# Attention, mixture of experts and channel mix in one kernel: value products of the windowed attention with the values stationary, two heads on the column halves, and the result turned back

### Which function is being tuned?

```python
scores = scale * np.matmul(q, k.transpose(0, 1, 3, 2))
keep = is_global | is_local
bias = -slopes[:, None, None] * dist[None, :, :]
scores = np.where(keep, scores + bias[None], -1000000000.0)
scores = scores - np.max(scores, axis=-1, keepdims=True)
a = np.exp(scores)
a = a / (np.sum(a, axis=-1, keepdims=True) + 1e-09)
return np.matmul(a, v).astype(np.float32)
```

### What does the change do?

The value products exchange their operands: the values (64 columns of one head) are loaded as weights, the turned probabilities stream through, and the result comes out with the head's dimensions on partitions 0 to 63 or 64 to 127, one head on each column half of the array. The result has tokens along its columns, so after each block of three steps ScalarE copies it to SBUF (`set_pv_t`), TensorE turns it back into `bank_t[:, 0]` (`turn_pv`), and VectorE divides from there. `bank_t[:, 0]` is also where pieces of q and k are turned; both wait for each other, and the steps at which q and k are turned are moved. ScalarE's copy of a piece of q or k now stands behind the exponentials of its step. Declarations of the buffer and two semaphores are left out here.

```diff
                 for hh in range(2):
                     nc.scalar.activation(window_bias(hp, hh), dist_w, ACT.Copy, scale=slopes[:, 2 * hp + hh:2 * hp + hh + 1]).then_inc(bias_set, 1)
 
+            def set_pv_t(q):
+                act.wait_ge(pv_done, 2 * CH * (q + 1))
+                if q >= 2:
+                    act.wait_ge(pv_turned, q - 1)
+                nc.scalar.activation(pv_t[:, q % 2, :], bank_c[:, q % 2, 0:CT], ACT.Copy).then_inc(pv_t_set, 1)
+
             def windowed_heads(hp):
                 for s in range(PAIRS):
+                    g = hp * PAIRS + s
                     cols = win_cols(s % QT)
+                    for q in range(HALVES):
+                        if set_step(q) == g:
+                            set_pv_t(q)
+                    for hh in range(2):
+                        exp_unit(hp * UNITS + 2 * s + hh, 2 * s + hh, cols, prob_w[:, g % 3, hh, 0:cols])
                     if s in TURN_SECOND:
                         set_qk_t(hp, 1, TURN_SECOND[s])
                     if s in TURN_NEXT and hp < HP - 1:
                         set_qk_t(hp + 1, 0, TURN_NEXT[s])
-                    for hh in range(2):
-                        exp_unit(hp * UNITS + 2 * s + hh, 2 * s + hh, cols, prob_w[:, (hp * PAIRS + s) % 3, hh, 0:cols])
                     if s in (1, 4):
                         fill_zeros(hp, s // 3)
                     if s == 6 and hp < HP - 1:
...
                 set_bias(0)
                 for hp in range(HP):
                     windowed_heads(hp)
+                for q in range(HALVES - 2, HALVES):
+                    set_pv_t(q)
             with act.Else():
                 with act.Fori(0, HP - 1) as hp:
                     dense_pair(hp, False)
...
 
             base = [0]
 
-            def finish_block(hp, kb, chain):
+            def finish_block(hp, kb, chain, src):
 
                 tile = kb * CH
                 cols = slice(kb * QT, (kb + 1) * QT)
-                dve.wait_ge(pv_done, hp * UNITS + (kb + 1) * QT)
                 ts(row_rec[:, cols], row_sum[:, cols], 1e-9, None, ALU.add).then_inc(dve_chain, 1)
                 dve.wait_ge(dve_chain, chain + 2 * kb + 1)
                 nc.vector.reciprocal(row_rec[:, cols], row_rec[:, cols]).then_inc(dve_chain, 1)
                 dve.wait_ge(dve_chain, chain + 2 * kb + 2)
                 tt(x_tok[:, tile:tile + CH, bass.ds(hp * P, P)].rearrange("p i (h d) -> p i h d", h=2),
-                   bank_c[:, kb % 2, 0:CH * P].rearrange("p (i h d) -> p i h d", i=CH, h=2),
+                   src[:, 0:CH * P].rearrange("p (i h d) -> p i h d", i=CH, h=2),
                    row_rec[:, cols].rearrange("p (i h o) -> p i h o", h=2, o=1).to_broadcast([P, CH, 2, DH]), ALU.mult).then_inc(block_done, 1)
 
             def set_probs_t(g):
...
 
             def window_block(q):
 
-                finish_block(q // BLOCKS, q % BLOCKS, base[0] + q // BLOCKS * (2 * BLOCKS))
+                dve.wait_ge(pv_turned, q + 1)
+                finish_block(q // BLOCKS, q % BLOCKS, base[0] + q // BLOCKS * (2 * BLOCKS), bank_t[:, 0, :])
 
             def window_pass():
                 for g in range(HP * PAIRS):
...
                     for hh in range(2):
                         bias_unit(2 * s + hh, prob_w[:, g % 3, hh, 0:cols], score_bank(g, hh)[:, 0:cols],
                                   window_bias(hp, hh)[:, dist_col(s % QT):dist_col(s % QT) + cols])
-                    if g % CH == 0 and g >= 2 * CH:
-                        window_block(g // CH - 2)
+                    for q in range(HALVES):
+                        if back_step(q) == g:
+                            window_block(q)
                 for g in range(HP * PAIRS - LAG_T, HP * PAIRS):
                     set_probs_t(g)
                 for q in range(HP * BLOCKS - 2, HP * BLOCKS):
...
                         dve.wait_ge(pv_done, n0 + c)
                     nc.vector.tensor_copy(prob_t, bank_b[:, 0:2, 0:SCORE_W]).then_inc(probs_t_set, 1)
                     if c % QT == QT - 1:
-                        finish_block(hp, c // QT, chain)
+                        dve.wait_ge(pv_done, n0 + c + 1)
+                        finish_block(hp, c // QT, chain, bank_c[:, c // QT % 2, :])
 
             fits = dve.value_load(windowed[0:1, 0:1], min_val=0, max_val=1)
             before = linked[0]
...
             def values(g):
                 b, i = g // QT % B, g % QT
                 cols = win_cols(i)
-                block_starts(g // PAIRS, 2 * (g % PAIRS))
+                q = g // CH
+                if i == 0:
+                    pe.wait_ge(v_got[b], g // PAIRS * (2 * 3 * 16) + 2 * 3 * 16)
+                if g % CH == 0 and q >= 2:
+                    pe.wait_ge(pv_t_set, q - 1)
                 pe.wait_ge(probs_t_set, g + 1)
-                for hh in range(2):
-                    d = slice(hh * DH, (hh + 1) * DH)
+                heads = [slice(hh * DH, (hh + 1) * DH) for hh in range(2)]
+                out_t = [bank_c[d, q % 2, i % CH * P:(i % CH + 1) * P] for d in heads]
+                if i > 0:
+                    for hh, d in enumerate(heads):
+                        mm(out_t[hh], v_back[:, b, i - 1, d], prob_t_w[:, g % 2, hh * cols:hh * cols + P], start=True, stop=False)
+                for hh, d in enumerate(heads):
                     own = (hh + 1) * cols - P
-                    if i > 0:
-                        mm(pv_bank(hh, i), prob_t_w[:, g % 2, hh * cols:hh * cols + P], v_back[:, b, i - 1, d], start=True, stop=False)
-                    last = mm(pv_bank(hh, i), prob_t_w[:, g % 2, own:own + P], v_in[:, b, i, d], start=i == 0, stop=True)
+                    last = mm(out_t[hh], v_in[:, b, i, d], prob_t_w[:, g % 2, own:own + P], start=i == 0, stop=True)
                 last.then_inc(pv_done, 2)
 
+            def turn_pv(q):
+
+                pe.wait_ge(pv_t_set, q + 1)
+                pe.wait_ge(qk_t_set, turns_before(back_step(q)))
+                if q >= 1:
+                    pe.wait_ge(block_done, q)
+                for n in range(CH):
+                    last = nc.tensor.transpose(bank_t[:, 0, n * P:(n + 1) * P], pv_t[:, q % 2, n * P:(n + 1) * P], ident[:, :])
+                last.then_inc(pv_turned, 1)
+
             def window_pass():
-                for g in range(HP * PAIRS + LAG_PV):
+                for g in range(back_step(HALVES - 1) + 1):
                     hp, s = g // PAIRS, g % PAIRS
                     if g < HP * PAIRS:
                         if s % QT == 0:
...
                         if g >= 2:
                             pe.wait_ge(scores_biased, 2 * g - 2)
                         scores(g)
+                    for q in range(HALVES):
+                        if back_step(q) == g:
+                            turn_pv(q)
+                    if 0 <= g - LAG_T < HP * PAIRS:
+                        turn_probs(g - LAG_T)
+                    if g < HP * PAIRS:
                         for turns, before, h, b in ((TURN_SECOND, 4, hp, 1), (TURN_NEXT, 8, hp + 1, 0)):
                             if s in turns and h < HP:
                                 pe.wait_ge(qk_t_set, hp * (4 * B) + before + turns[s])
+                                for q in range(HALVES):
+                                    if back_step(q) == g - 1:
+                                        pe.wait_ge(block_done, q + 1)
                                 turn_qk(h, b, turns[s])
-                    if 0 <= g - LAG_T < HP * PAIRS:
-                        turn_probs(g - LAG_T)
-                    if g >= LAG_PV:
+                    if 0 <= g - LAG_PV < HP * PAIRS:
                         values(g - LAG_PV)
 
             def dense_pair(hp, last):
```

More of the change, by code:

```diff
@@ L98, in attention_moe_mix @@
         row_rec = sb("row_rec", [P, UNITS])
+        pv_t = sb("pv_t", [P, 2, CH * P])
         region_at = nc.sbuf_base
@@ L278, in attention_moe_mix @@
         block_done = sem("block_done")
+        pv_t_set = sem("pv_t_set")
+        pv_turned = sem("pv_turned")
         small_in = sem("small_in")
@@ L411, in attention_moe_mix, with set_step, back_step, turns_before @@
         prob_bank = bank_b[:, 0, :]
-        TURN_SECOND = {2: 0, 3: 1, 4: 2, 5: 3}
-        TURN_NEXT = {7: 0, 8: 1, 9: 2, 10: 3}
+        TURN_SECOND = {0: 0, 2: 1, 3: 2, 5: 3}
+        TURN_NEXT = {6: 0, 8: 1, 9: 2, 11: 3}
+        HALVES = HP * BLOCKS
+        def set_step(q):
+            return CH * q + 2 * CH
+        def back_step(q):
+            return CH * q + 2 * CH + 1
+        def turns_before(g):
+            hp, s = g // PAIRS, g % PAIRS
+            n = sum(t < s for t in TURN_SECOND) + sum(t < s for t in TURN_NEXT) + 4
+            return min(hp * (4 * B) + n, HP * 4 * B)
         def x_bank(j):
```

### What does the profiler show before the change?

How to read it: one execution, slowest core, us unless ns; L and a number is a source line. 1 busy time by engine, 2 the same in 40 slices (tenths; PEclk the granted TensorE clock), 3 DMA queues, 4 the chain that set the end, 5 groups by cost and what they waited for, 6 DMA issues and landing times.

```text
span 580.5 us, 9323 instructions
## 1 busy us (share of the span) xinstructions
PE 541.1 (93%) x2990; PEld 454.7 (78%) x2991; DVE 333.8 (58%) x612; ACT 259.4 (45%) x548; POOL 168.6 (29%) x178
## 2 busy tenths in 40 slices
PE   8899999987879999999999999946899999999997
PEld 7777888862868888787778778846888988988986
DVE  3588767844762225573973961275437837837782
ACT  3556676521041226373765832365435434434420
POOL 5074005100360002240432420066515315315300
PEclk9899999989679999999999999967899999999999
DMA  9999698910138214755694848143000100100101
GB/s 156 316 262 248 145 235 251 355 37 0 71 148 305 94 36 133 246 180 200 248 321 159 302 159 267 57 123 106 0 1 1 54 0 0 54 0 0 55 2 54
DMA packets 76067, 78.06 MB, mean 134 GB/s; under 512 B 51248, under 2 KB 51264, under 8 KB 76032
## 3 DMA queue, kind: packets, MB, share of 16 engines
q1 hardware_dynamic: 65664, 54.01, 31.6%
q10 hardware_dynamic: 6960, 12.85, 6.9%
q0 software_dynamic: 3408, 10.77, 5.3%
HBM read 58.48 MB, written 19.14 MB: 134 GB/s over the span
## 4 chain that ended last, share of the span: by engine, by line
PE 69%; DVE 8%; issue 6%; ACT 5%; POOL 5%; DMA 2%; SPq 2%; DVEq 1%; ACTq 0%; POOLq 0%
PE bank_a L1451 7%; PE bank_a L1453 7%; PE bank_a L1452 7%; PE bank_c L1451 5%; PE bank_c L1453 5%; PE bank_c L1452 5%; PE bank_b L1452 4%; PE bank_b L1451 4%; PE bank_b L1453 4%; PE bank_b L1324 4%; PE bank_c L1338 3%; DVE w_lo L1143 3%; ACT w_hi L767 3%; PE bank_c L1337 2%; POOL x_tok L638 2%
## 5 line engine op out<-in xcount | busy, mean ns | idle before, releaser
L1143 DVE TENSOR_TENSOR w_lo<-mix_w,w_hi 128x1024 fp32r<-128x1024 f32 x44 | 67.4, 1576 | 3.1 <-ACT w_hi L767 3.1
L767 ACT ACTIVATE w_hi<-mix_w 128x1024 fp32r<-128x1024 f32 x56 | 55.9, 1056 | 24.5 <-DVEq L1136 15.7
L699 ACT ACTIVATE region<-region,neg_max 128x256 f32<-128x256 f32 (+1 forms) x96 | 46.3, 483 | 36.6 <-DVE neg_max L945 36.6
L1451 PE MATMUL bank_a<-w_hi,xe_hi 128*128 128x512 f32 x128 | 52.9, 413 | 4.2 <-DVE xe_lo L1147 4.2
L1451 PE MATMUL bank_c<-w_hi,hid_hi 128*128 128x512 f32 x128 | 53.1, 415 | 0.0
L1451 PE MATMUL bank_a<-x_hi,mix_w_hi 128*128 128x384 f32 x128 | 45.7, 357 | 6.6 <-POOL x_lo L646 4.6
L1453 PE MATMUL bank_a<-w_hi,xe_lo 128*128 128x512 f32 x128 | 51.3, 401 | 0.0
L1452 PE MATMUL bank_a<-w_lo,xe_hi 128*128 128x512 f32 x128 | 51.2, 400 | 0.0
L1453 PE MATMUL bank_c<-w_hi,hid_lo 128*128 128x512 f32 x128 | 50.4, 394 | 0.0
L1452 PE MATMUL bank_c<-w_lo,hid_hi 128*128 128x512 f32 x128 | 50.3, 393 | 0.0
L1158 DVE TENSOR_TENSOR hid_lo<-bank_b,hid_hi 128x512 fp32r<-128x512 f32 x32 | 22.1, 691 | 44.5 <-ACT hid_hi L807 25.3
(11 more groups left out here) (241 smaller groups left out, 1301.7 us busy)
## 6 DMA issues: line engine op xcount, KB each, us to landing
mix_w<-in_moe_w SPq DMA_DIRECT2D x64, 512.0 KB, 5.7
x_sorted<-zeros ACTq DMA_DIRECT2D x4, 1536.0 KB, 6.8
region<-x_sorted ACTq DMA_DIRECT2D x17, 256.0 KB, 3.5
y_sorted<-region POOLq DMA_DIRECT2D x16, 256.0 KB, 2.8
region<-in_q SPq DMA_DIRECT2D x16, 192.0 KB, 5.0
region<-in_k SPq DMA_DIRECT2D x16, 192.0 KB, 5.2
region<-in_v SPq DMA_DIRECT2D x16, 192.0 KB, 4.2
out<-region SPq DMA_DIRECT2D x12, 256.0 KB, 2.0
```

The lines of the kernel that those rows point to most:

```text
L699: nc.scalar.activation(src, src, ACT.Exp, bias=neg_max[:, c:c + 1], scale=-1.0, accum_out=row_sum[:, c:c + 1]).then_inc(probs_ready, 1)
L767: nc.scalar.activation(w_hi[s][:, piece(n)], raw[:, piece(n)], ACT.Copy).then_inc(w_hi_split, 1)
L1143: tt(w_lo[s][:, piece(n)], raw[:, piece(n)], w_hi[s][:, piece(n)], ALU.subtract).then_inc(w_split[n], 1)
L1451: mm(out, lhs[0], rhs[0], start=first, stop=False)
```

### How fast was the old version?

| what | value |
|---|---|
| time, median of 3 runs (lowest, highest) | 579.47 us (579.3, 581.51) |
| the profiled execution: its own time, its span | 582.1 us, 580.5 us |
| PE, PEld busy, share of the span | 541.1 us (93%), 454.7 us (78%) |
| DVE, ACT, POOL busy | 333.8 (58%), 259.4 (45%), 168.6 (29%) |
| 60 to 90 us (inside the windowed pass): PE, DVE, ACT busy | 30.00, 21.56, 20.44 us |
| granted TensorE clock from 60 to 90 us | 1.00 |

### What was predicted before the run?

TensorE's own order of work was taken to bound the windowed pass. Three steps lose 1.5 + 0.4 and win 0.75 to 1.2, about 1 us worse in some 13 groups, plus 1 in the tail: 14 us, so 593 us (574 to 604).

### Did it help?

The edit cost 6.8% of the run time.

| kernel | median | runs |
|---|---|---|
| before | 580.21 us | 579.3 to 581.51 (4) |
| changed | 620.16 us | 617.54 to 621.9 (4) |

The ratio is 1.068 (95% interval 1.063 to 1.073): 39.95 us slower. The profiled execution of the changed kernel has a span of 619.7 us, 39.2 more than before. The last division of the windowed pass ends at 158.76 + 0.56 = 159.32 us; before it ended at 120.66 + 0.56 = 121.22 us. So 38.1 of the 39.2 us arise in the pass.

The account below looks back on a forecast made before the run.

Parts of the forecast that it names:

- The column halves overlap: Value products of a windowed-pass step: if the two heads overlap on column halves, 0.45 to 0.6 us instead of 0.84.
- Both waits that the prediction named: TensorE, every three steps: turn back waits 0.9 us for ScalarE's q/k copy; next q/k turn waits 0.6 for VectorE's division.
- The tail: Tail of the windowed pass: 1 us more, added to the loss of the some 13 three-step groups.
- Three steps lose 1.5 + 0.4 and win 0.75 to 1.2: Windowed pass: two waits (1.5 us) and turn back (0.4) against shorter products; about 1 us worse per three steps.
- The turn back: TensorE's three transposes of the product block, claimed to cost about 0.4 us in three steps.
- the win: Shorter value products on TensorE: 0.25 to 0.4 us a step less, 0.75 to 1.2 in three steps.
- The counter-case of the prediction: Windowed pass: TensorE's order absorbs both waits, 10 us won, so 570 us; chance of faster 0.22.

### Why was the prediction right in its direction and wrong in its size?

The prediction was 593 us with a range of 574 to 604; the change took the kernel from 580.21 to 620.16 us. Slower was right, with a chance of 0.68, and the reason given, that the exchanged products are shorter but bring new waits, was right. The loss was 40 us where 13 to 14 were forecast, so the size was missed by a factor of three.

**The main cause.** ScalarE's copy of a turned piece of q or k was put behind the two exponentials of its step. TensorE waits for that copy, ahead of the turn back and ahead of the scores of the next batch, and 28.0 of the 40 us come from there: with only the copies put ahead of the exponentials again, the changed kernel took 592.15 us. And in the kernel before, without any of the new products and with the turns in the new order, the late copies alone made the difference between 582.93 and 631.71 us (by the wait ahead of the scores and a granted clock of 0.73 instead of 1.00).

**What was right.** The column halves overlap: the products took 0.59 us a step against 0.84, as estimated (0.45 to 0.6). Eight instructions, each streaming 128 columns, need 0.59 us, while three turns of 128 columns need 0.33, which would be 0.88 for eight. The Trainium skill, "TensorEngine Tiling (Array Packing)", section "Key Properties", says that tiles run weight loads and matmuls in parallel, and these 0.59 us agree. Both waits that the prediction named are in the trace: 0.77 to 1.53 us ahead of most turns back in the middle of the pass (0.9 forecast) and 0.64 to 0.87 us ahead of most turns of q or k that follow a division (0.6 forecast). The tail was right too: from the end of the last product to the end of the last division it is 2.15 us (157.17 to 159.32), where it was 1.02.

**The step that failed: "Three steps lose 1.5 + 0.4 and win 0.75 to 1.2".** This sum, two waits and a turn back against shorter products, came to about 1 us in three steps. Measured from one division to that of two blocks later, six steps took 17.78 us (75.57 to 93.35) in the changed kernel; before, six steps took 12.77 on average (63.19 to 101.50 for eighteen). That is 2.5 us lost in three steps. First the eighteen steps of the kernel before, then the six of the changed one; columns: window and length in us, busy time (and instructions) of PE, PEld, DVE, ACT and POOL, granted clock, DMA share, GB/s:

```profile
63.19:101.50 38.31, 38.31 (x308) 31.77 (x307) 28.14 (x109) 25.16 (x89) 7.93 (x6) 1.00 0.83 222
```

```profile
75.57:93.35 17.78, 12.70 (x108) 8.32 (x108) 9.15 (x36) 8.77 (x32) 0.00 (x0) 1.00 0.40 85
```

TensorE was not idle in the steps before and is idle for 5.08 of the 17.78 us now, while its busy time is the same (12.70 against 12.77). So the loss of a step is waiting, and these terms were wrong:

- A third wait was left out of the sum. The scores of the next batch or head pair need the last copied piece of k, and that copy was late as well: 9.1 us in 7 waits of the pass, 1.23 to 1.70 us each, or 0.6 us in three of these six steps.
- The two waits of the sum were somewhat larger than 0.9 and 0.6: 1.2 us ahead of the turn back and 0.75 ahead of the next turn of q or k in three steps, 11.5 and 11.1 us in the whole pass. (The prediction's own terms for the first, 2.5 less 1.7, give 0.8.)
- The turn back took 0.52 us in three steps, not 0.4, and the win stood at the low end: three times 0.25. Of the 0.35 to 0.8 us that were to be won between the two, almost nothing is seen in these steps; with the waits gone (copies early, the block turned back into another bank) six steps took 12.21 us, 0.28 less in three.
- The clock was taken as unchanged, and in the six steps above it was. It stayed at 1.00 from 25 to 121 us before, and was 0.95 on average between 25 and 159 us in the changed kernel, with stretches at 0.50 behind some of the idle times of TensorE (from 48 to 50 us, behind a wait of 1.24). With the copies early it was 1.00 again, and TensorE was busy 6.45 us less for the same work.

**The rest of the 40 us.** The shared bank, by which a turn of q or k waits for the division, costs 9.5 us once the copies are early (592.15 against 582.63 us with a bank of its own for the turn back). What then remains with the turns of q and k in their old order too, the exchanged products with copy and turn back in full, is 1.0035 times the kernel before (1.001 to 1.006), 581.91 against 579.78 us. So the exchange wins nothing even without these waits, although TensorE is busy 4.7 us less in the pass: other waits took 3.3 us of it back, a longer gap behind the last division 1.2. The counter-case of the prediction, 570 us if the order absorbs both waits, is refuted as well: with both waits removed the kernel took 582.63 us, and 581.91 with the old order of the turns.

The shares are nearly the same in the other order: with the turn back put into a bank of its own first and the copies still late, the kernel took 612.3 us, 7.9 less, and putting the copies early then took off 29.7. But the single waits do not add up. That bank took away the wait ahead of the turn back and the wait for the division, 22.6 us in all; the scores and the turns of q and k then waited 18.2 us for the copies instead of 9.1, and the granted clock averaged 0.93. The late copies are the larger part either way.

### What carries over to other kernels?

ScalarE worked through its instructions in the order written, so a short copy that frees a buffer or feeds another engine belongs ahead of work that waits for a third engine; here copies of half a microsecond each, put behind two exponentials, cost 28 to 49 us. Before two uses are put into one PSUM bank, write down for each who must have read it last: a bank that was free anyway (the products' own, after their copy) took 8 to 9.5 us off. And where TensorE paces a stage, list every consumer of a moved instruction, not only the new one, and remember that idle time may be paid twice, once as the wait and once by a lower clock after it.

### What did the runs show of the hardware that was not expected?

Short waits of TensorE can come with a loss of several times their length by the clock. In the kernel before with the new order of the turns and the late copies alone, TensorE idled 11.0 us in the 143 us from 25 to 168 us, in seven waits of 1.45 us and smaller ones, and the granted clock averaged 0.73; with the copies early the clock was 1.00, and TensorE was busy 36.8 us less. Behind six of the seven waits the clock fell from 2.4 to 1.2 GHz within 1.3 us, for 10 to 14 us each; behind one it did not. Windows of this kernel behind that one and behind the next (columns as in the windows of six steps above):

```profile
64.00:74.00 10.00, 8.55 (x70) 7.14 (x69) 6.70 (x26) 6.39 (x23) 0.00 (x0) 1.00 0.76 178
84.00:94.00 10.00, 10.00 (x51) 8.37 (x48) 4.41 (x18) 3.27 (x13) 0.00 (x0) 0.55 0.54 154
```

TensorE had waited 1.45 us up to 69.18 and up to 83.68 us; the first time the clock stayed full, the second time it was 0.50 from 85 to 98 us although TensorE was busy all the while. At the full clock six steps took 14.3 us (divisions at 64.31 and 78.62), and across the slow stretch 19.8 (78.62 and 98.43). Idle time alone does not do it: the changed kernel idled more (34.6 of 134 us) and lost less clock (0.95), and with its copies early it idled 13.0 of 106 us at a clock of 1.00. Why the same wait lowers the clock six times and not the seventh, and what sets these kernels apart, the runs do not settle.
